# Local attention, attention experts and channel mix in one kernel: attention of one batch and experts of the preceding one put into one block

## The chip, the cores and the metric

The kernel runs on one core of one Trainium2 chip. The metric is the device time of one execution in microseconds (us), the median of several runs.

## The reference

Three layers follow one another on B = 4 batches of S = 576 tokens (32 global ones, then 512 local ones), D = 512 features. All data are fp32.

```python
# 1. attention, 8 heads of 64: global tokens see all, local ones the globals and 32 tokens to either side
out_g = sm(scale * q_g @ [k_g, k_l].T) @ [v_g, v_l]
out_l = sm([scale * q_l @ k_g.T, where(|i - j| <= 32, scale * q_l @ k_l.T, -1e9)]) @ [v_g, v_l]
# x: (B, 576, 512), the heads side by side

# 2. four causal attention experts, each token weighs its two best
logits = x @ w_gate                       # (B, 576, 4), softmax over the top 2 -> w
out += mask_e * w_e * (softmax(causal(scale * (x @ wq[e]) @ (x @ wk[e]).T)) @ (x @ wv[e]) @ wo[e])

# 3. channel mix with the token before
xk = mu_k * x + (1 - mu_k) * x_prev       # x_prev: x one token later, zero at the start of a batch
xr = mu_r * x + (1 - mu_r) * x_prev
out = sigmoid(xr @ w_r) * (relu(xk @ w_k) ** 2 @ w_v)
```

## The kernel before, in words

All matmuls of the experts and of the mix run as three passes (`three_passes`, L39 to L47): each operand is kept as a high and a low half (weights and x alike), and high by low, low by high and high by high are added in PSUM. A high half is a copy on ACT, a low half a subtraction on POOL or DVE. x is kept with features on partitions.

The program is three blocks, one after another, with a barrier of all engines between them.

`attention_phase` (L100) works through 12 units per batch: for each half (four heads) four local units (two heads, 256 tokens each) and a global unit of two parts. In step i PE turns the probabilities of unit i-3 (L426), turns keys, queries or globals that are due (L353 to L376), turns the result of unit i-6 back (L462), weighs V for unit i-4 (L440, L449) and scores unit i (L410, for globals L398 and L401). DVE adds the mask (L619), takes maxima (L623), normalises (L645 to L652) and copies keys (L592); ACT takes exponentials (L530), copies turned probabilities (L538), queries (L514) and outputs (L553). Each kind of tile has PSUM banks of its own: `ps_T`, `ps_S`, `ps_P`, `ps_O`, `ps_X`. Every engine takes its steps in the order of the code, batch after batch. SP loads Q, K (L252), globals (L247) and V (L261 to L264), and copies V to shifted places (L273), each behind the buffer that must be free. Behind the first batch's loads it loads the experts' weights (L284 to L292); ACT (L572) and POOL split them in 16 pieces, from step 6 of batch 0 on (`SPLIT_FROM = 6`).

`moe_phase` (L702) works through 9 units per batch: two pairs of experts by four row blocks of 128 tokens, and one for the last 32 tokens. PE scores a unit (L905 to L921), turns its probabilities one unit later (L933, L939), weighs the values two units later (L954, L967), with projections and outputs in between. DVE takes the maxima (L1221), ACT the exponentials (L1067), POOL multiplies by the inverse sum and the gate's share (L1334, L1342). The outputs of batch b-1 are computed among the units of batch b and stored in a second tensor, `xD` (L1084); DVE then turns x and xD into "token before" and "difference" (`keep_step`, L1252 and L1254). In the first batch the weights of the mix, w_k and w_r, are loaded and split in 24 halves. After the last batch a tail computes the remaining outputs and the first hidden chunks.

`channel_mix_phase` (L1366) takes nine chunks of 256 tokens: hidden layer (w_k), square, receptance (w_r), value layer (w_v). w_v is loaded inside this block (L1435) into five places and split by ACT (L1505), POOL (L1539) and DVE (L1572). DVE mixes a chunk with four instructions for each of k and r (L1551).

```python
                    last = nc.vector.scalar_tensor_tensor(out=mixed[:, which, d, 0:n], in0=step_tok[:, d, at],
                                                              scalar=mu[:, which, d:d + 1], in1=before_tok[:, d, at],
                                                              op0=ALU.mult, op1=ALU.add)
```

Of the kernel before, what the change touches and what calls it, by code (L numbers as in the profile page):

```python
# [16 lines left out]
FP32 = mybir.dt.float32  # L17
# [5 lines left out]
P = 128  # L23
# [11 lines left out]
def due(b, n):  # L35

    return n > 0 or not isinstance(b, int) or b > 0


# [8 lines left out]


def project_qk(nc, keep, out, kind, ep, half):  # L50

    wh, wl = (keep.WQH, keep.WQL) if kind == 0 else (keep.WKH, keep.WKL)
    sl, xs = slice(P * ep, P * ep + P), slice(HALF * half, HALF * half + HALF)
    three_passes(nc, out, [(wh[:, c, sl], wl[:, c, sl], keep.XH[:, c, xs], keep.XL[:, c, xs])
                           for c in range(DC)]).then_inc(keep.qk_done, 1)


def keep_q(nc, keep, src, ep, half):

    if half == 1:  # L60
        for k in range(2):
            rows = slice(64 * k, 64 * k + 64)
            nc.scalar.activation(keep.QX[rows, ep, k, :], src[rows, HALF - SG:HALF], ACT.Copy, scale=SCALE)
    nc.scalar.activation(keep.QTm[:, ep, HALF * half:HALF * half + HALF], src, ACT.Copy, scale=SCALE).then_inc(keep.q_kept, 1)


def keep_k(nc, keep, src, ep, half):
    nc.vector.tensor_copy(keep.KTm[:, ep, HALF * half:HALF * half + HALF], src).then_inc(keep.k_kept, 1)
# [31 lines left out]
def attention_phase(nc, keep, q_l, k_l, v_l, q_g, k_g, v_g, moe_wq, moe_wk, moe_wv, moe_w_gate, moe_wo):  # L100

    xT, ident, identb = keep.xT, keep.ident, keep.identb
    UH, UB = 6, 12
    NW, VD = 14, DH + 1
    STRING = 22 * SG
    ql_h, kl_h, vl_h = (a.rearrange("b h s d -> (b h) s d") for a in (q_l, k_l, v_l))
    qg_h, kg_h, vg_h = (a.rearrange("b h s d -> (b h) s d") for a in (q_g, k_g, v_g))  # L110

    def window(s):

        c, kind = divmod(min(max(s, 1), 14) - 1, 3)
        return 4 * c + (0, 2, 3)[kind], (0, 5, 10)[kind] + c

    with ExitStack() as stack:
        m = Memory(nc, stack)

        QKn = m.sbuf("QKn", [P, 2, 2, 4, 4, DH])  # L120
        Gn = m.sbuf("Gn", [SG, 2, 2, 4, DH])
        VW = m.sbuf("VW", [P, 2, NW, 4, VD])
        QT = m.sbuf("QT", [P, 2, SL])
        KS = m.sbuf("KS", [P, 4, STRING])
        GT = m.sbuf("GT", [P, 2, 2, SG])
        GQ = m.sbuf("GQ", [P, 2, 2, 2, SG])
        probs = m.sbuf("probs", [P, 4, 2, 2, P])
        probs_g = m.sbuf("probs_g", [P, 6, P])
        PTs = m.sbuf("PTs", [P, 2, 4, P])
        xn = m.sbuf("xn", [P, 2, 2, P])  # L130
        nmax = m.sbuf("nmax", [P, 4, 4])
        nmax_g = m.sbuf("nmax_g", [P, 3])
        den = m.sbuf("den", [P, 2, 4])
        rinv = m.sbuf("rinv", [P, 2, 4])
        mask = m.sbuf("mask", [P, 4, 4, SG], BF16)
        above = m.sbuf("above", [P, 4, SG], BF16)
        below = m.sbuf("below", [P, 4, SG], BF16)
        zerob = m.sbuf("zerob", [P, SG], BF16)
        ones = m.sbuf("ones", [P, 6, SG])
        raw_qk = m.sbuf("raw_qk", [P, 2, DC, 4, DH])  # L140
        raw_v = m.sbuf("raw_v", [P, DC, 4 * DH + 4])
        raw_o = m.sbuf("raw_o", [P, 2, D])

        ps_T = m.psum("ps_T", [P, 512])
        ps_S = m.psum("ps_S", [P, 2, 512])
        ps_P = m.psum("ps_P", [P, 2, 512])
        ps_O = m.psum("ps_O", [P, 2, 512])
        ps_X = m.psum("ps_X", [P, 512])
# [554 lines left out]

# [947 lines left out]
```

## Time and profile before

| what | value |
| --- | --- |
| median of 3 runs | 654.04 us (651.9 to 656.6) |
| span of the profiled execution | 654.1 us |
| PE busy | 578.7 us, 88% of the span |
| DVE busy | 321.4 us, 49% |
| ACT busy | 276.8 us, 42% |
| POOL busy | 96.3 us, 15% |
| attention block | 0 to 186 us |
| experts' block | 186 to 409.5 us |
| channel mix | 409.8 us to the end |

Busy time is that of the engine's own instructions in this one execution; PE is TensorE's matmuls. The profiled span and the median of the runs are the same to 0.1 us. The boundaries of the blocks are read from the timeline, at the last instruction of one and the first of the next.

### The profile page before, as it was taken

To read this page: it belongs to the slowest core of one execution; us is meant where nothing else is said; L and a number is where in the kernel's file an instruction comes from. 1 tells how busy PE (TensorE), PEld (TensorE's weight loads), DVE (VectorE), ACT (ScalarE), POOL (GpSimd) and SP (SyncE) were. 2 spreads that over 40 slices of the span, in tenths; PEclk is the share of its full clock that TensorE was granted. 3 is DMA by queue.
4 is the path that set the end of the run, shared out by engine and by line. 5 is a ranking of instruction groups with operands and counts; after the bars stand their busy time and mean duration, and the time that the engine had idled before them with its cause. 6 is when DMAs were issued, how large, how long until landed. Compare 5 with 4: busy or idle time off the path is not lost. (4 is left out here: it accounts for less than half of the span.)

```text
span 654.1 us, 16023 instructions
## 1 busy us (share of the span) xinstructions
PE 578.7 (88%) x6100; PEld 478.2 (73%) x6100; DVE 321.4 (49%) x807; ACT 276.8 (42%) x733; POOL 96.3 (15%) x189
## 2 busy tenths in 40 slices
PE   5718976896898899989989979799999999999998
PEld 3516654674685598779759749688989899898986
DVE  5424756575625435634653684754435344343412
ACT  3409756585645534533544453534133141322301
POOL 2006100010036412221232331300000000000000
PEclk9976989798999699989999998999999999999999
DMA  6697576766022100000000000400000000000000
GB/s 150 153 214 159 116 166 159 172 153 156 3 67 80 33 2 2 2 1 0 0 1 17 2 1 2 130 33 1 32 16 16 32 0 32 0 32 16 17 33 16
DMA packets 75409, 36.23 MB, mean 55 GB/s; under 512 B 68320, under 2 KB 68320, under 8 KB 75360
## 3 DMA queue, kind: packets, MB, share of 16 engines
q1 hardware_dynamic: 75360, 35.56, 22.0%
q8 instruction: 33, 0.54, 0.4%
q14 instruction: 16, 0.13, 0.1%
HBM read 21.77 MB, written 4.46 MB: 40 GB/s over the span
## 5 line engine op out<-in xcount | busy, mean ns | idle before, releaser
L44 PE MATMUL ps_H<-XH,w_kL 128*128 128x256 f32 (+1 forms) x288 | 81.5, 283 | 1.2 <-ACT square L1514 1.2
L1514 ACT ACTIVATE square<-ps_H 128x512 f32<-128x512 f32 (+1 forms) x36 | 20.5, 573 | 143.7 <-PE ps_H L46 141.6
L46 PE MATMUL ps_H<-XH,w_kH 128*128 128x256 f32 (+1 forms) x288 | 81.0, 281 | 0.0
L45 PE MATMUL ps_H<-XL,w_kH 128*128 128x256 f32 (+1 forms) x288 | 81.0, 281 | 0.0
L44 PEld LDWEIGHTS ps_H<-XH,w_kL 128*128 128x128 f32 x288 | 54.8, 190 | 2.1 <-ACT square L1514 1.4
L44 PE MATMUL ps_V<-w_vH,HL 128*128 128x512 f32 x136 | 53.8, 396 | 2.1 <-DVE HL L1566 2.1
L45 PEld LDWEIGHTS ps_H<-XL,w_kH 128*128 128x128 f32 x288 | 54.9, 190 | 0.4
L46 PEld LDWEIGHTS ps_H<-XH,w_kH 128*128 128x128 f32 x288 | 54.8, 190 | 0.0
L45 PE MATMUL ps_V<-w_vL,HH 128*128 128x512 f32 x136 | 53.7, 395 | 0.0
L46 PE MATMUL ps_V<-w_vH,HH 128*128 128x512 f32 x136 | 53.5, 394 | 0.0
L1582 DVE TENSOR_TENSOR square<-square 128x512 f32<-128x512 f32 (+1 forms) x36 | 24.4, 680 | 45.3 <-ACT square L1514 45.3
L1067 ACT ACTIVATE probs_m<-ps_H,nmax_m 128x128 f32<-128x128 f32 (+3 forms) x64 | 33.2, 523 | 31.0 <-DVE nmax_m L1221 30.9
L1599 DVE TENSOR_TENSOR gate<-ps_V,gate 128x512 f32<-128x512 f32 x17 | 11.8, 692 | 64.5 <-PE ps_V L46 64.5
L530 ACT ACTIVATE probs<-probs,nmax 128x128 f32<-128x128 f32 x128 | 40.7, 392 | 4.9 <-DVE nmax L623 4.9
L619 DVE TENSOR_TENSOR probs<-ps_S,mask 128x512 f32<-128x512 f32 x32 | 22.1, 691 | 40.9 <-PE ps_S L410 40.8
L538 ACT ACTIVATE PTs<-ps_P 128x512 f32<-128x512 f32 (+1 forms) x48 | 26.8, 559 | 34.5 <-PE ps_P L426 34.2
L1342 POOL TENSOR_SCALAR probs_m<-probs_m,rinv_m,coef 128x128 f32<-128x128 f32 (+3 forms) x64 | 39.2, 622 | 0.0
L449 PE MATMUL ps_O<-VW,PTs 128*32 128x65 f32 x1024 | 22.7, 233 | 15.8 <-DMA VW<-VW 14.9
L462 PE MATMUL ps_X<-ident,xn 128*128 128x128 f32 x72 | 15.8, 294 | 22.8 <-ACT xT L553 19.0
L449 PEld LDWEIGHTS ps_O<-VW,PTs 128*32 128x32 f32 x1024 | 17.5, 116 | 22.2 <-issue 20.7
L1221 DVE TENSOR_REDUCE nmax_m<-ps_H 128x1 f32<-128x128 f32 (+3 forms) x64 | 28.4, 484 | 10.9 <-PE ps_H L921 10.7
L44 PEld LDWEIGHTS ps_V<-w_vH,HL 128*128 128x128 f32 x136 | 25.9, 190 | 8.2 <-DVE HL L1566 2.6
(238 smaller groups left out, 1435.9 us busy)
## 6 DMA issues: line engine op xcount, KB each, us to landing
out_dram<-gate SPq DMA_DIRECT2D x17, 256.0 KB, 2.0
QKn<-in_k_l_dram SPq DMA_DIRECT2D x32, 128.0 KB, 2.6
QKn<-in_q_l_dram SPq DMA_DIRECT2D x32, 128.0 KB, 2.8
VW<-in_v_l_dram SPq DMA_DIRECT2D x40, 96.0 KB, 2.1
VW<-VW SPq DMA_DIRECT2D x24, 130.0 KB, 3.7
VW<-VW SPq DMA_DIRECT2D x8, 325.0 KB, 3.6
VW<-VW SPq DMA_DIRECT2D x8, 260.0 KB, 3.9
raw_b<-in_moe_w_k_dram SPq DMA_DIRECT2D x8, 256.0 KB, 2.8
```

The source lines that it names most:

```text
L44: nc.tensor.matmul(out, al, bh, start=(starts and k == 0), stop=False)
L45: nc.tensor.matmul(out, ah, bl, start=False, stop=False)
L46: last = nc.tensor.matmul(out, ah, bh, start=False, stop=(ends and k == n - 1))
L449: last = nc.tensor.matmul(out[SG * k:SG * k + SG, at:at + VD], PTs[:, u % 2, 2 * r + n, SG * k:SG * k + SG], VW[:, hf, w, 2 * (pair % 2) + ...
L530: last = nc.scalar.activation(pr, pr, ACT.Exp, bias=nmax[:, place(u), at:at + 1])
L538: nc.scalar.activation(PTs[:, u % 2, 0:n, :].rearrange("p j q -> p (j q)"), ps_P[:, u % 2, 0:P * n], ACT.Copy).then_inc(pt_kept, 1)
L619: nc.vector.tensor_tensor(pr, ps_S[:, :, 0:2 * P].rearrange("p r (n k) -> p r n k", n=2), mask[:, 2 * t:2 * t + 2, :, :].rearrange("p n a ...
L1067: nc.scalar.activation(probs[:, slot, r, 0:n], ps_S[:, r, 0:n], ACT.Exp, bias=nmax[:, slot, r:r + 1], accum_out=den[:, slot, r:r + 1]).the ...
L1221: nc.vector.tensor_reduce(nmax[:, slot, r:r + 1], ps_S[:, r, 0:n], AX.X, ALU.max, negate=True).then_inc(maxed, 1)
L1342: last = nc.gpsimd.tensor_scalar(pr, pr, rinv[:, slot, r:r + 1], coef[:, i, 2 * ep + r:2 * ep + r + 1], ALU.mult, ALU.mult)
L1514: nc.scalar.activation(square[:, g % 2, 0:2 * n], ps_H[:, g % 2, 0:2 * n], ACT.Relu).then_inc(relued, 1)
L1582: nc.vector.tensor_tensor(square[:, g % 2, 0:2 * n], square[:, g % 2, 0:2 * n], square[:, g % 2, 0:2 * n], ALU.mult).then_inc(squared, 1)
```

## The change

The three blocks become: `attention_and_experts`, `last_experts` and `channel_mix_phase`. All loops are written out (no loop on the engines' sequencers).

- The shared block has 53 steps. Steps 0 to 16 are attention alone: batch 0 and five steps of batch 1. From step 17 on, 36 steps hold a unit of attention (batches 1 to 3) and a slot of the experts (batches 0 to 2, 12 slots each) side by side. The lags of the attention are 2, 3 and 4 steps, before 3, 4 and 6. A unit of the experts is scored in slot s, turned at the end of slot s+1, weighed in slot s+2; slots 0, 1, 3, 4 hold projections, 2 the values, 5 to 8 two outputs each, 9 to 11 neither.
- In a shared step one PSUM bank (`bank_A`) holds turned probabilities, turned keys, queries or globals, and turned-back outputs in turn; one pair (`bank_U`) holds the attention's scores, its weighed values and the experts' turned probabilities in turn.
- Q and K lie in a ring of three pairs. The experts' weights are loaded behind the first two pairs of batch 1, into memory that the experts use later (`scratch`), and split from step 9 on, two pieces a step.
- The experts' outputs overwrite x in place (`xP`, with one zero column ahead). `xD` and `keep_step` are gone; `mix` makes the token difference itself, one subtraction of 128 x 4 x 256 a chunk and, where a batch begins inside a chunk, one more small instruction.
- The last batch's experts have a block of their own, in which w_k and w_r are split in 12 pieces of 512 columns, one a slot; the raw w_v is loaded there.

```diff
-                def step(b, i):
-                    turn_at(b, i, G_AT, turn_global)
-                    stage(b, i, TURN, turn_probs)
...
-                    stage(b, i, BACK, turn_back)
...
-                    stage(b, i, WEIGH, weigh)
-                    if i < UB:
-                        scores(b, i)
...
+                for t in range(STEPS):
+                    at.turn_probs(t)
+                    if not shared(t):
+                        at.turn(t)
+                        at.turn_back(t)
+                        at.weigh(t)
+                        at.scores(t)
+                        continue
+                    b, s = slot_of(t)
+                    ex.scores(b, s)
+                    at.weigh(t)
+                    ex.first(b, s)
+                    at.turn(t)
+                    ex.weigh(b, s)
+                    at.scores(t)
+                    at.turn_back(t)
+                    ex.second(b, s)
+                    ex.turn_probs(b, s, t)
...
+                    b, s = slot_of(t)
+                    ex.gate_ranks(b, s)
+                    ex.maxima(b, s)
+                    at.norm(t)
+                    ex.gate_shares(b, s)
+                    ex.keep_keys(b, s, 0)
+                    at.keep_keys(t)
+                    ex.y_low(b, s)
+                    at.maxima(t)
+                    ex.invert(b, s)
+                    ex.keep_keys(b, s, 1)
+                    at.split_lo(t)
+                    ex.keep_probs(b, s)
...
-                def keep_step(b, dc):
...
-                    nc.vector.tensor_copy(xT[:, dc, b - 1, 1:S], xD[:, dc, b - 1, 0:S - 1]).then_inc(prev_kept, 1)
-                    dve.wait_ge(prev_kept, 4 * b - 4 + dc + 1)
-                    nc.vector.tensor_tensor(xD[:, dc, b - 1, :], xD[:, dc, b - 1, :], xT[:, dc, b - 1, :],
-                                            ALU.subtract).then_inc(step_kept, 1)
...
+def mix(nc, dve, keep, c, which, n, done):
...
+    if which == 0:
+        nc.vector.tensor_tensor(keep.step[:, :, 0:n], xP[:, :, at + 1:at + 1 + n], xP[:, :, at:at + n], ALU.subtract).then_inc(keep.stepped, 1)
+        dve.wait_ge(keep.stepped, c + 1)
+    for d in range(DC):
+        last = nc.vector.scalar_tensor_tensor(out=mixed[:, which, d, 0:n], in0=keep.step[:, d, 0:n], scalar=mu[:, which, d:d + 1],
+                                              in1=xP[:, d, at:at + n], op0=ALU.mult, op1=ALU.add)
...
+                for f in range(8):
+                    sp.dma_start(keep.raw_v[:, f, :], w_v[P * f:P * f + P, :]).then_inc(keep.v_raw_loaded[f], 16)
```

On PE, before, a step of an attention batch (turning probabilities, turning queries or keys, turning back, weighing, scoring) reads so, each tile in its own bank:

```order
L426 MATMUL ps_P<-ident,probs 128x128 x4
L368 MATMUL ps_T<-ident,QKn 128x128 x4
L462 MATMUL ps_X<-ident,xn 128x128 x2
L449 MATMUL ps_O<-VW,PTs 32x65 x16
L410 MATMUL ps_S<-KS,QT 32x128 x16
```

On PE, now, the same kind of step in the shared block (slot 11 of the first batch of experts, with the scores of a global unit; `scratch` is the experts' probabilities, values and turned probabilities):

```order
L491 MATMUL bank_A<-ident,probs 128x128 x4
L857 MATMUL bank_S<-causal,identb 128x128 x2
L860 MATMUL bank_S<-KTm,QTm 128x512 x2
L525 MATMUL bank_U<-VW,PTs 32x65 x16
L425 MATMUL bank_A<-ident,QKn 128x128 x4
L920 MATMUL bank_Y<-scratch 64x128 x4
L457 MATMUL bank_U<-KS,GQ 64x480 x2
L460 MATMUL bank_U<-KS,GQ 64x64 x2
L541 MATMUL bank_A<-ident,xn 128x128 x2
L887 MATMUL bank_U<-ident,scratch 128x128 x6
```

The experts' scores, weighing (L920) and turning (L887) now stand between the attention's pieces, and the attention's five pieces use two banks, `bank_A` and `bank_U`, of which the latter is also the experts' for turning.

On SP, before, the copies of V of the first batch are followed at once by the experts' weights, and then by batch 1:

```order
L273 DMA VW<-VW 32x1040 x3
L273 DMA VW<-VW 64x1040
L284 DMA raw_qk<-in_moe_wq_dram 128x4x64 x4
L284 DMA raw_qk<-in_moe_wk_dram 128x4x64 x4
L287 DMA raw_v<-in_moe_wv_dram 128x4x64 x4
L289 DMA raw_v<-in_moe_w_gate_dram 128x4x4
L292 DMA raw_o<-in_moe_wo_dram 128x512 x2
L294 UNCONDITIONAL_BRANCH
```

On SP, now, the weights stand behind the globals of batch 1's first half and behind two of its pairs of heads; the rows show the second of these pairs:

```order
L271 DMA QKn<-in_k_l_dram 128x4x64 x2
L271 DMA QKn<-in_q_l_dram 128x4x64 x2
L299 DMA scratch<-in_moe_wq_dram 128x4x64 x4
L299 DMA scratch<-in_moe_wk_dram 128x4x64 x4
L301 DMA scratch<-in_moe_wv_dram 128x4x64 x4
L302 DMA scratch<-in_moe_w_gate_dram 128x4x4
L304 DMA scratch<-in_moe_wo_dram 128x512 x2
```

Two loads of globals and four more of the first pair stand ahead of these rows, behind the same copies of V: ten DMAs that came after the weights before.

## Rows read from the trace of the kernel before

**Rows 1.** Windows by stage: window, us, each engine's busy time (instructions), PE clock, DMA share, GB/s.

```profile
35.90:51.20 15.30, 0.00 (x0) 0.00 (x1) 1.68 (x5) 3.54 (x11) 2.09 (x3) 0.61 0.98 211
...
127.00:164.00 37.00, 29.52 (x736) 21.51 (x738) 25.53 (x68) 25.91 (x76) 2.29 (x4) 0.95 0.69 159
...
285.30:338.50 53.20, 49.87 (x423) 40.97 (x421) 26.78 (x81) 23.71 (x74) 11.24 (x26) 0.97 0.00 0
```

**Rows 2.** Waits of PE, whole span: tile and line, releaser: us, times, longest.

```profile
PE ps_X L462 <- ACT xT L553: 19.0, 8, 15.5
PE ps_O L449 <- DMA VW<-VW: 14.9, 3, 5.4
...
PE ps_Pm L939 <- POOL probs_m L1342: 4.4, 6, 1.3
...
PE ps_V L44 <- DVE HL L1566: 2.1, 1, 2.1
```

**Rows 3.** Timeline of SP: start, us, instruction (issue of DMAs), around the weights.

```profile
28.91 0.48 SPq L264 DMA_DIRECT2D VW<-in_v_l_dram  x1
31.06 4.05 SPq L273 DMA_DIRECT2D VW<-VW  x6
...
35.16 2.90 SPq L284 DMA_DIRECT2D raw_qk<-in_moe_wq_dram  x4
...
43.67 1.02 SPq L292 DMA_DIRECT2D raw_o<-in_moe_wo_dram  x2
```

**Rows 4.** Timeline of ACT, first split of a weight, with the idle time before it.

```profile
47.66 1.03 ACT L572 ACTIVATE WQH<-raw_qk 128x256 fp32r<-128x256 f32 x3 [15.39 <-DMA raw_o<-in_moe_wo_dram]
```

**Rows 5.** Groups by form, 122 to 147 us (attention): busy us, mean ns, idle before.

```profile
L530 ACT ACTIVATE probs<-probs,nmax 128x128 f32<-128x128 f32 x28 | 8.9, 394 | 1.2 <-DVE nmax L623 1.2
L619 DVE TENSOR_TENSOR probs<-ps_S,mask 128x512 f32<-128x512 f32 x8 | 5.5, 691 | 5.1 <-PE ps_S L410 5.1
...
L623 DVE TENSOR_REDUCE nmax<-probs 128x4 f32<-128x512 f32 x7 | 4.8, 686 | 0.2
L538 ACT ACTIVATE PTs<-ps_P 128x512 f32<-128x512 f32 x8 | 4.8, 596 | 3.5 <-PE ps_P L426 3.5
...
L652 DVE TENSOR_TENSOR xn<-ps_O,rinv 128x256 f32<-128x256 f32 x7 | 3.0, 424 | 0.2
...
L592 DVE COPY KS<-ps_T 128x480 f32<-128x480 f32 x3 | 2.0, 654 | 0.2 <-PE ps_T L368 0.2
```

**Rows 6.** Timeline of PE: the turning back that opens each half of a batch.

```profile
120.42 0.42 PE L462 MATMUL ps_X<-ident,xn 128*128 128x128 f32 x1
...
135.35 0.27 PE L462 MATMUL ps_X<-ident,xn 128*128 128x128 f32 x1
```

**Rows 7.** Groups by form, 231.3 to 338.5 us (experts), widest unit.

```profile
L1067 ACT ACTIVATE probs_m<-ps_H,nmax_m 128x512 f32<-128x512 f32 x9 | 6.1, 682 | 5.8 <-DVE nmax_m L1221 5.8
L1342 POOL TENSOR_SCALAR probs_m<-probs_m,rinv_m,coef 128x512 f32<-128x512 f32 x8 | 6.1, 768 | 0.0
...
L1221 DVE TENSOR_REDUCE nmax_m<-ps_H 128x1 f32<-128x512 f32 x8 | 5.2, 687 | 2.9 <-PE ps_H L921 2.9
```

**Rows 8.** Timeline, all engines, at the boundary between experts and channel mix.

```profile
408.76 0.73 DVE L1254 TENSOR_TENSOR xD<-xD,xT 128x544 f32<-128x544 f32 x1
...
409.76 1.28 SPq L1435 DMA_DIRECT2D raw_c<-in_moe_w_v_dram  x3
```

**Rows 9.** Timeline of DVE in the first chunk of the channel mix.

```profile
415.19 0.69 DVE L1572 TENSOR_TENSOR w_vL<-raw_c,w_vH 128x512 fp32r<-128x512 f32 x1 [2.69 <-ACT w_vH L1505]
...
418.20 1.78 DVE L1572 TENSOR_TENSOR w_vL<-gate,w_vH 128x512 fp32r<-128x512 f32 x1
```

**Rows 10.** Timeline of PE after an idle stretch in the attention.

```profile
90.27 0.19 PE L353 MATMUL ps_T<-zerob,identb 128*128 128x32 bf16 x1 [3.24 <-DMA Gn<-in_k_g_dram]
...
90.89 1.11 PE L426 MATMUL ps_P<-ident,probs 128*128 128x128 f32 x4
...
93.98 0.66 PE L426 MATMUL ps_P<-ident,probs 128*128 128x128 f32 x4
```

More of the change, by code:

```diff
@@ new lines, in _ @@
+                pe.wait_ge(a.dve_set, 1)
+                at.turn(-1)
+                pe.wait_ge(a.dve_set, 3)
+                for t in range(STEPS):
+                    at.turn_probs(t)
+                    if not shared(t):
+                        at.turn(t)
[13 more added lines that the diff above has]
+                    ex.turn_probs(b, s, t)
@@ new lines, in last_experts @@
+def last_experts(nc, keep, e, mu_k, mu_r, w_k, w_r, w_v):
+    a, last = keep.attention, B - 1
+    pieces = [(w_k[P * c:P * c + P, n:n + 512], keep.w_kH[:, c, n:n + 512], keep.w_kL[:, c, n:n + 512])
+              for c in range(DC) for n in (0, 512)]
+    pieces += [(w_r[P * c:P * c + P, :], keep.WRH[:, c, :], keep.WRL[:, c, :]) for c in range(DC)]
+    NRAW = 4
+    mix_hi = [keep.XH[:, :, FIRST * n:FIRST * n + FIRST] for n in range(2)]
+    mix_lo = [keep.XL[:, :, FIRST * n:FIRST * n + FIRST] for n in range(2)]
+    MIX_AT, HIGH_AT, LOW_AT = (5, 7), (6, 8), (7, 9)
@@ L825, in moe_phase @@
[L825 to L839 removed]
+        raw = m.sbuf("raw_b", [P, NRAW, 512])
@@ L1012, in _ @@
-                run(pe, batch, tail)
+                ex = experts_tensor(nc, pe, keep, a, e)
+                for s in range(SLOTS):
+                    ex.scores(last, s)
+                    ex.first(last, s)
+                    ex.weigh(last, s)
+                    ex.second(last, s)
+                    ex.turn_probs(last, s, None)
+                ex.weigh(B, 0)
+                pe.wait_ge(keep.mix_lo, 1)
+                pe.wait_ge(w_lo, len(pieces))
+                pe.wait_ge(e.exped, 2 * MIXED * B)
@@ L1363, in _, with channel_mix_phase @@
-                run(pool, batch, lambda b: None)
-def channel_mix_phase(nc, keep, w_v, out):
-    T, CH, FF = B * S, 256, 1024
+                ex = experts_pool(nc, pool, keep, e)
+                for s in range(SLOTS):
+                    ex.scale(last, s)
+                    src, hi, lo = pieces[s]
+                    pool.wait_ge(w_hi, s + 1)
+                    nc.gpsimd.tensor_tensor(lo, raw[:, s % NRAW, :], hi, ALU.subtract).then_inc(w_lo, 1)
+def channel_mix_phase(nc, keep, e, out):
+    T, CH, FF = B * S, FIRST, 1024
@@ L1501, in square_hi @@
                                          ACT.Copy).then_inc(h_hi, 1)
-                def weight_hi(k):
-                    act.wait_ge(raw_loaded[k % RAW], 16 * (k // RAW + 1))
-                    nc.scalar.activation(PIECES[k][0], place[k % RAW], ACT.Copy).then_inc(w_hi, 1)
-                def chunk(c):
-                    first = isinstance(c, int) and c == 0
+                for c in range(NC):
                     n = size(c)
```

2331 lines of the change are left out of this document (1172 added, 1159 removed).

## Prediction

> **What bounds the kernel now.** I read the windows by stage first, then the list of what TensorE (PE) waited for, then the timelines of SP, ACT and PE around the longest wait, last the groups of instructions by form.
>
> The windows [rows 1] show three regimes. Between 35.90 and 51.20 us PE does nothing while the DMA engines are 98% busy at 211 GB/s. A warm attention batch (127 to 164) takes 37.00 us with PE busy 29.52, DVE 25.53, ACT 25.91: no engine is full, they wait for each other. A batch of the experts (285.3 to 338.5) takes 53.20 with PE busy 49.87, DVE 26.78, ACT 23.71: PE bounds it. From 338.5 to the end at 654.1 PE is nearly full. PE's waits [rows 2] agree: 19.0 us under the turning back (L462), 15.5 of them in one piece, which is the hole at 36 to 51; 14.9 us for the copies of V; 4.4 us for POOL's scaling.
>
> The hole's cause is on SP and ACT. SP issues the experts' weights only after the copies of V, from 35.16 to 44.69 [rows 3]; ACT, which works in order, stands 15.39 us at the first split and starts it at 47.66 [rows 4]. Behind it stand the attention's copies and exponentials.
>
> **The change, part by part.** I work against the profiled span, 654.1, which equals the median of the runs (654.04) to 0.1 us. New time = A (17 steps of attention alone) + B (36 shared steps) + C (the new block boundary) + D (last batch of experts and the channel mix).
>
> *A.* The hole stays. ACT reaches the first split (now step 9, before 6) around 40 us by its pieces, and the weights come later than before: ten more DMAs stand ahead of them, at 0.51 us each (1.02 for two, [rows 3]), so +5.1. Of the pause of 1.7 us before the V copies (28.91 + 0.48 to 31.06, [rows 3]) the loads of another pair now fill some 1.2. 47.66 + 5.1 - 1.2 = 51.6. From there ACT's own sum sets the end of step 16: 16 splits at 0.36 (three in 1.03, [rows 4]) 5.8; seven copies of turned probabilities at 0.60 or less 3.85; exponentials of five local units at 1.27 (4 x 0.32, L530) and a global one at 0.93, 7.3; copies of outputs, queries and globals and the four upper halves of x, 6.7 by their rows ([rows 5] has the two largest groups). That is 23.6. Scaling ACT's busy 25.91 per batch of 12 units to seven steps gives 15.1, plus the splits 20.9: the lower bound. After the hole the granted clock of PE is 1.2 of 2.4 GHz for a while (mean 0.61 over that window, [rows 1]) and PE bounds about one step; I add 2.6. A = 51.6 + 23.6 + 2.6 = 78 (75 to 81).
>
> *B.* Two kinds of work now share each step, so PE's dense sum comes first. Half an attention batch, from one turning back to the same one of the next half, is 135.35 - 120.42 = 14.93 us [rows 6], with about 1.3 of gaps: 13.6, or 27.3 a batch. The experts are 49.87 busy [rows 1]; the sum of the distances between starts, without the modelled tails, is 47.7; I take 48.8. Together 76.1 a batch, 6.3 a step. The first of the three has no outputs to compute (-6.2, 48 matmuls of about 0.13) and lagging pieces that don't exist yet (-2.7); the last has the attention drained in its last five steps (-8.4). Dense and with no wait: 211 for the three.
>
> Waits come from two sources. First, banks: in a shared step one PSUM bank carries turned probabilities, turned keys or queries, and turned-back x in turn, and another pair carries the attention's scores, its results and the experts' turned probabilities. PE may write the next only when ACT or DVE has read the last. Between two such uses PE has 0.6 to 1.5 us of projections, outputs or weighing, which covers a copy of 0.60 (L538) or an add of 0.69 (L619, [rows 5]) with its hand-over of 0.1 to 0.2 in steps 0 to 8 of 12, but not in steps 9 to 11, which have no projection and no output. Second, DVE's and ACT's order: DVE ends step 11 with maxima of a global unit (2.0), two halves of x (1.4), a key copy (0.84, L592 and a short one) and the experts' pair of maxima (1.3, L1221, [rows 7]), about 9.5 us after the step begins, where PE has 5.5 to 7; so the weighing of step 0 waits about 2.2. ACT in step 6 has 4.6 us in front of the copy that the turning back waits for: about 1.4 to 1.8. Steps 9, 10 and 11: 1.2, 1.2, 1.5. The rest 0.3 or less each. Sum 9.5 a batch. So 67.2 + 10.0 = 77.2 for the first batch (its halves of x come late as well), 76.1 + 9.5 = 85.6 for the second, 67.7 + 5.6 = 73.3 for the third, in which five steps have no attention: B = 236, 6.56 a step; its ends are 211 with no wait and 262 by a rival below.
>
> The wait for POOL's scaling [rows 2] gets no shorter by its own time (0.77 for 128x512, twice, [rows 7]), but the experts turn a unit at the end of the step after the one that scores it; a step is now 6.6 us, and that covers two maxima 1.4, two exponentials 1.5, the inverse 0.35 and the scaling 1.75: 5.0 for the widest unit.
>
> *C.* Shared block to last block is a full barrier. The last scores' chain through DVE, ACT and POOL ends some 6 us after PE began them while PE has 2.5 us left: 3.5, and 0.3 to 0.5 for the boundary (DVE ends at 409.49, SP issues at 409.76, [rows 8]). C = 4. A step less wait, from 0 to 6, is the range.
>
> *D.* Before, the last batch and the mix ran from 338.5 to 654.1: 315.6. The experts' last batch now splits twelve pieces of w_k and w_r, two more on ACT than PE hid, and the last POOL difference stands ahead of the first hidden layer: +2 to +3.5. Against it, the token difference is gone from the block's end (0.73 at 408.76, [rows 8]), -0.5, and W_v is loaded earlier. Before, DVE's lower half of a piece of W_v takes 0.69 alone (415.19) and 1.78 beside POOL's (418.20) [rows 9]; loading earlier moves the start but not that, so at most the 2.1 us that PE waits there (ps_V, [rows 2]) comes back: -1.5. The difference made in the mix costs DVE about 1.4 us (1024 columns, by 0.73 for the 544 of [rows 8]) a chunk of some 28, in which it is under half busy: 0, and if that cover were gone nine times 1.4 = 13. D = 315.6 + 1.5 = 317 (313 to 321).
>
> The Trainium skill, "SBUF — State Buffer", section Who interferes with whom, says that a DVE instruction with two SBUF inputs contends with a GpSimd instruction that reads SBUF. The trace agrees by the pair 0.69 and 1.78 us; by that rule the gain from the early load of W_v is capped, as taken above.
>
> Sum: 78 + 236 + 4 + 317 = **635**, 19 less than before (-2.9%). The gain is the waits of the attention alone (7.5 a batch, plus its part of 14.9 for V), less what the banks give back.
>
> **The rivals.** *Waits vanish (17%).* The scheduler's neighbours always cover each other: B = 211, and the time 610. For it: DVE's 25.53 + 26.78 = 52.3 and ACT's 49.6 are far under 76 a batch [rows 1]. Against it: steps 9 to 11.
>
> *The bank pair sets every step (12%).* One round through it is serial: the attention weighs (0.60), DVE normalises (0.82, of which L652 is 0.42), PE scores (0.60), DVE adds the mask (0.69), PE turns the experts' probabilities (0.66, as the four at 93.98 [rows 10]), DVE and ACT copy them (0.56), and the next weighing; six hand-overs 0.9. That is 4.8 [rows 5]. DVE's other work lies inside the round when it stands in front in its order: experts' maxima 1.0, the attention's reduction 0.69 (L623), inverse 0.34, a third of a key copy 0.3. All of it makes 7.1, with hand-overs of 0.25 7.6. From a mean step of 7.08 the change gives nothing. At 7.3: B = 262, the time 661, slower. For it: DVE is the engine in four of six links; against it: half of that other work falls while PE does its projections.
>
> The Trainium skill, "Perfetto Trace Analysis", section Optimization Strategy, says that interleaving two regimes with different contended engines can improve, and that consistent bubbles can mean too few PSUM or SBUF buffers. The trace bears out the first by [rows 1]; the second speaks for this rival, and by it the time is 661.
>
> *The clock.* After 3.24 us idle PE's four transposes took 1.11 instead of 0.66 (90.89 against 93.98, [rows 10]); each such drop costs about 1.8 us. If the waits of steps 9 to 0 bring one drop a batch, +5; if they bring one every two steps, +32, and the case above is reached. *The change doesn't do what it says:* that the hole goes. It doesn't, by A; if it did, 12 less.
>
> **How the numbers follow.** Chances: my sum 0.61, waits vanish 0.17, bank round 0.12, clock 0.05, hole shorter 0.05. Range 608 to 658: the lower end takes in the dense case, the upper one ends just under the bank round; about one in ten is left out above, fewer below. A measurement of this kernel can tell about 1% from no change. Faster by over 1% means under 647.5, a mean step under 6.90: 0.78. Slower by over 1% means over 660.6, above 7.26: 0.10, two thirds of the bank round and some of the clock. Between: 0.12.
>
> **What would show it.** Right: a hole in PE of about 12 us that ends near 52; step 17 near 78; 36 steps of 6.3 to 6.9 with PE's waits at steps 9 to 0, for DVE and ACT; the last block from 318 on, the mix's time a chunk unchanged. Wrong: PE waits of a microsecond in most shared steps for the bank pair, a mean step over 7.1, a granted clock under 0.9 there; or no hole at 40; or a mix in which PE waits for DVE.

## The result, and the profile after

The changed kernel takes 648.85 us (median of 20 runs, 644.41 to 653.22) against 651.81 us before (20 runs, 649.75 to 657.11); the ratio is 0.9943, 95% interval 0.9919 to 0.9967. That is faster by 0.6%, where 2.9% was forecast: 3 us in place of 19, and under the 1% that the forecast called distinguishable. 648.85 lies inside the range of 608 to 658.

The profiled execution has a span of 644.4 us and took 646.07. A time is thus 1.7 us above its span, and this execution was 2.8 us under the median of its kernel. By the same 1.7 the profiled execution of before took about 655.8, an estimate, 4 us above the median of its 20 runs. So 9.7 us between the two spans stand for 3 us between the medians, and the equality of span and median on which the prediction was built was chance.

The windows by stage of the profiled execution after, columns as in [rows 1]; the stages are the attention alone, the three shared batches, the last experts and the rest (the 4.34 us of the boundary, 314.56 to 318.90, have no line):

```profile
0.00:75.76 75.76, 51.38 (x973) 36.50 (x973) 39.09 (x125) 42.10 (x119) 17.77 (x41) 0.93 0.74 171
75.76:159.60 83.84, 70.62 (x1073) 54.82 (x1073) 47.19 (x142) 44.19 (x135) 14.73 (x29) 0.96 0.41 94
159.60:244.94 85.34, 77.35 (x1159) 62.25 (x1158) 47.02 (x140) 47.95 (x144) 15.89 (x30) 0.98 0.28 65
244.94:314.56 69.62, 66.50 (x914) 53.74 (x912) 36.73 (x114) 38.45 (x114) 14.22 (x27) 1.00 0.01 2
318.90:403.75 84.85, 74.11 (x560) 61.12 (x560) 32.96 (x84) 34.32 (x96) 29.29 (x38) 0.88 0.20 63
403.75:644.40 240.65, 236.75 (x1428) 210.69 (x1428) 115.32 (x187) 68.05 (x113) 5.74 (x4) 1.00 0.05 19
```

The same last two stages of the kernel before, cut at the same instructions (from the first projection of the last batch, from PE's first matmul after the block boundary):

```profile
338.50:410.40 71.90, 65.89 (x560) 56.29 (x560) 37.76 (x102) 30.61 (x90) 19.02 (x36) 0.98 0.02 5
410.40:654.10 243.70, 238.39 (x1428) 211.81 (x1428) 104.32 (x173) 68.54 (x113) 5.86 (x4) 0.99 0.08 27
```

Here is the loss. PE runs the same 560 matmuls in the stage of the last experts, but is busy 74.11 us with them and not 65.89, at a mean granted clock of 0.88 and not 0.98; and it idles 10.7 us and not 6.0. The stage is 12.95 us longer in this pair of traces; in the traces of two runs below that leave this block as it is (the mask first, and the fill in slot 9) it takes 80.9 and 82.8 us, 9 to 11 longer. The channel mix is 3.05 shorter, with DVE 11 us busier, 10.2 of them by the token difference, and PE none the worse; another trace of the old mix, with the full clock all through, takes 242.1, so about 1.6 of the 3.05 are a drop of the clock in the trace above. Up to 318.9 the sum came out as forecast, 318.9 against 318, but with luck: three traces of runs below, whose code is the same up to there, reach this point at 321.2, 321.4 and 324.5.

PE's waits over the whole span, as in [rows 2]:

```profile
PE bank_U L887 <- DVE probs L687: 7.1, 5, 2.5
PE bank_S L491 <- ACT probs L590: 7.0, 4, 3.9
...
PE bank_W L39 <- PEq L1228: 4.3, 1, 4.3
...
PE bank_S L844 <- ACT scratch L1012: 2.8, 1, 2.8
```

The 15.5 us of before are gone from the list; the longest are now the block boundary (4.3), the weights' wait (3.9), two of 3.2 in the first 23 us, one in the last block (2.8, L844) and two of 2.5 us for the attention's mask in the shared block (L887). The first split on ACT and the weights on SP, answering to [rows 3] and [rows 4]:

```profile
38.23 2.96 SPq L299 DMA_DIRECT2D scratch<-in_moe_wq_dram  x4
...
47.93 1.17 SPq L304 DMA_DIRECT2D scratch<-in_moe_wo_dram  x2
```

```profile
46.85 0.44 ACT L615 ACTIVATE xP<-bank_W 64x64 f32<-64x64 f32 x2
51.73 0.72 ACT L635 ACTIVATE WQH<-scratch 128x256 fp32r<-128x256 f32 x2 [4.45 <-DMA scratch<-in_moe_wo_dram]
```

The weights come when forecast (51.6), but ACT arrives at 47.3 and not at 40. The hole on ACT shrank from 15.4 to 4.5 us: the first split stands in step 9 and no longer in step 6, so ACT has more of the attention to do before it.

What makes the wait of 2.8 us in the last block, from the timeline of all engines there (slots 5 to 7):

```profile
348.94 1.24 DVE L1331 TENSOR_TENSOR step<-xP 128x1024 f32<-128x1024 f32 x1
...
350.22 3.00 DVE L1334 SCALAR_TENSOR_TENSOR mixed<-step,mu,xP 128x256 f32<-128x256 f32 x4
...
350.69 1.46 POOL L1459 TENSOR_TENSOR w_kL<-raw_b,w_kH 128x512 fp32r<-128x512 f32 x1
...
353.14 1.28 DVE L1150 TENSOR_REDUCE nmax_m<-bank_S 128x1 f32<-128x512 f32 x2
354.19 0.69 ACT L1012 ACTIVATE scratch<-bank_S,nmax_m 128x512 f32<-128x512 f32 x1 [4.69 <-DVE nmax_m L1150]
...
355.70 0.19 PE L844 MATMUL bank_S<-causal,identb 128*128 128x32 bf16 x1 [2.81 <-ACT scratch L1012]
```

DVE makes the token difference and mixes half of the first chunk in one lump of 4.2 us, while POOL subtracts a piece of w_k beside it; the maxima of slot 6, whose scores were done before 350, stand behind the lump; ACT idles 4.69 us for them, PE 2.81 for ACT. What the clock then does, in windows of the same execution:

```profile
353.00:357.00 4.00, 1.30 (x6) 0.44 (x6) 2.22 (x6) 2.81 (x8) 0.88 (x2) 0.99 0.26 68
357.00:363.00 6.00, 6.00 (x28) 3.71 (x28) 1.27 (x5) 2.40 (x7) 2.94 (x5) 0.50 0.13 45
378.00:390.00 12.00, 9.08 (x51) 6.49 (x50) 2.99 (x8) 3.58 (x10) 6.37 (x9) 0.64 0.00 0
```

After the wait PE is busy for six microseconds without a gap, at 1.2 GHz; from 378 to 390 it is busy for 9.08 of 12 us, at a mean clock of 0.64.

### The profile page after: what moved, and what is told of

Same layout as the page of the kernel before. It is cut to its first block and busy times, and to the rows that moved or that the text cites. A ratio compares the mean times of both kernels' runs of the same rounds, so it can differ in the third digit from the quotient of the medians.

```text
span 644.4 us, 15116 instructions
## 1 busy us (share of the span) xinstructions
PE 576.7 (90%) x6100; PEld 479.1 (74%) x6100; DVE 320.4 (50%) x791; ACT 276.2 (43%) x721; POOL 100.2 (16%) x172
## 5 line engine op out<-in xcount | busy, mean ns | idle before, releaser
L39 PE MATMUL bank_S<-XH,w_kL 128*128 128x256 f32 (+1 forms) x288 | 81.7, 284 | 2.1 <-issue 1.1
L40 PE MATMUL bank_S<-XL,w_kH 128*128 128x256 f32 (+1 forms) x288 | 81.2, 282 | 0.0
L41 PE MATMUL bank_S<-XH,w_kH 128*128 128x256 f32 (+1 forms) x288 | 81.2, 282 | 0.0
L39 PEld LDWEIGHTS bank_S<-XH,w_kL 128*128 128x128 f32 x288 | 55.0, 191 | 3.1 <-issue 1.6
L40 PEld LDWEIGHTS bank_S<-XL,w_kH 128*128 128x128 f32 x288 | 55.0, 191 | 0.4
L41 PEld LDWEIGHTS bank_S<-XH,w_kH 128*128 128x128 f32 x288 | 55.0, 191 | 0.0
L39 PE MATMUL bank_W<-w_vH,HL 128*128 128x512 f32 x136 | 53.1, 391 | 0.7 <-DVE HL L1608 0.7
L40 PE MATMUL bank_W<-w_vL,HH 128*128 128x512 f32 x136 | 53.0, 390 | 0.0
L41 PE MATMUL bank_W<-w_vH,HH 128*128 128x512 f32 x136 | 53.0, 390 | 0.0
L1215 POOL TENSOR_SCALAR scratch<-scratch,rinv_m,coef 128x128 f32<-128x128 f32 (+3 forms) x64 | 41.8, 663 | 0.0
L1150 DVE TENSOR_REDUCE nmax_m<-bank_S 128x1 f32<-128x128 f32 (+3 forms) x64 | 28.3, 484 | 15.4 <-PE bank_S L860 15.0
L887 PE MATMUL bank_U<-ident,scratch 128*128 128x128 f32 x160 | 25.1, 291 | 11.2 <-DVE probs L687 7.1
```

The costliest lines, as they stand in the source:

```text
L39: nc.tensor.matmul(out, al, bh, start=(starts and k == 0), stop=False)
L40: nc.tensor.matmul(out, ah, bl, start=False, stop=False)
L41: last = nc.tensor.matmul(out, ah, bh, start=False, stop=(ends and k == n - 1))
L887: last = nc.tensor.transpose(ps_P[:, r, P * j:P * j + P], e.probs[:, u % 2, r, P * j:P * j + P], keep.ident[:])
L1150: nc.vector.tensor_reduce(e.nmax[:, slot, r:r + 1], ps_S[:, r, 0:n], AX.X, ALU.max, negate=True).then_inc(e.maxed, 1)
L1215: last = nc.gpsimd.tensor_scalar(pr, pr, rinv[:, slot, r:r + 1], e.coef[:, i, 2 * ep + r:2 * ep + r + 1], ALU.mult, ALU.mult)
```

## The experiments

Four theories for the loss. Theory 1: the mixing in lumps, which the change moved from single instructions (before, L1269 in units 2 to 8) into two lumps. Theory 2: w_k and w_r, now split on ACT and POOL during the last batch. Theory 3: slots 9 to 11 of the last block have neither projections nor outputs. Theory 4: a wait in slot 9 of the shared block. All times below stand beside the kernel before on the same chip (651.6 to 653.2), and are told against the changed kernel's 648.85, whose own before was 651.81. By the ratios to before, the gains over the changed kernel come out up to 1.3 us larger or smaller.

**The lumps moved to slots 1 and 2.**

```diff
-    MIX_AT, HIGH_AT, LOW_AT = (5, 7), (6, 8), (7, 9)
+    MIX_AT, HIGH_AT, LOW_AT = (1, 2), (6, 8), (7, 9)
```

> The changed kernel lost about 12.8 us in the block of the last experts (84.0 us from 318.8 to 402.8 in its trace, 71.2 before), of which some 8 are PE at half clock and some 4.6 more idle time. Theory 1 (lumps): DVE mixes the first chunk in two lumps (4.2 us in slot 5, 2.7 in slot 7) that stand ahead of the maxima of the next slot; PE waits 2.8 and 1.6 us for the exponentials behind them, and its clock falls to half after the first. Here the lumps stand in slots 1 and 2, where PE has dense projections. By theory 1 the wait of 2.8 us and the half clock at 356 to 364 go: the block 6 to 8 us shorter, the time about 642. By theory 2 (the splits of w_k and w_r on ACT and POOL delay the chain in slots 5 to 11) within 2 us of the changed kernel, 648.9. By theory 3 (slots 9 to 11 have neither projections nor outputs to cover the chain) the waits at 356 go but those from 375 to 390 stay: 645 to 646.

641.02 us (6 runs), ratio to before 0.9821 (0.9786 to 0.9856): 7.8 less, as theory 1 had it. In its trace the last block takes 75.2 us and not 84.85; the lumps are also shorter where they stand now (1.67 us for each four mixing instructions, not 3.00 and 2.68). Its scores of slot 7 (L844) begin at 358.7 with no wait, and the windows around them and over slots 10 and 11 read:

```profile
357.00:363.00 6.00, 6.00 (x47) 3.73 (x43) 1.90 (x7) 4.24 (x10) 2.97 (x4) 1.00 0.20 49
...
374.00:386.00 12.00, 7.20 (x48) 4.49 (x49) 4.50 (x11) 4.39 (x12) 8.39 (x11) 0.86 0.20 77
```

PE does 47 matmuls in six microseconds at full clock where it did 28 at half. Slots 10 and 11 (the second row) keep idle time, 4.8 of 12 us, at a mean clock of 0.86; that would be theory 3's part.

**The weights' splits moved to slots 0 to 3.**

```diff
-                    act.wait_ge(raw_loaded[s % NRAW], 16 * (s // NRAW + 1))
-                    nc.scalar.activation(pieces[s][1], raw[:, s % NRAW, :], ACT.Copy).then_inc(w_hi, 1)
+                    for n in range(3 * s, min(3 * s + 3, len(pieces))):
+                        act.wait_ge(raw_loaded[n % NRAW], 16 * (n // NRAW + 1))
+                        nc.scalar.activation(pieces[n][1], raw[:, n % NRAW, :], ACT.Copy).then_inc(w_hi, 1)
```

(The same loop on POOL.)

> The twelve pieces of w_k and w_r are split three a slot in slots 0 to 3 of the last block, not one a slot in 0 to 11; the lumps stay where they are. Theory 1 (lumps): the wait of 2.8 us in slot 7 stays, within 2 us of the changed kernel, 648.9. Theory 2 (splits): the waits for POOL and ACT in slots 9 to 11 go with their half clock, 5 to 8 us less, about 642. Theory 3 (no cover): 0 to 2 less.

645.45 us (639.67 to 648.27), ratio 0.9891 (0.9845 to 0.9938): 3.4 less, between the two forecasts, and not clear of the noise, since the changed kernel's interval (0.9919 to 0.9967) overlaps. The block takes 78.7 us in its trace and the wait at L844 falls from 2.8 to 1.4, though the lumps stay where they are. But the first lump is shorter:

```profile
354.56 1.43 DVE L1331 TENSOR_TENSOR step<-xP 128x1024 f32<-128x1024 f32 x1
356.02 1.67 DVE L1334 SCALAR_TENSOR_TENSOR mixed<-step,mu,xP 128x256 f32<-128x256 f32 x4
```

The four mixing instructions take 1.67 us and not 3.00. POOL's last subtraction ends at 352.2 here, ahead of them; in the changed kernel one ran beside each lump (from 350.69 and from 366.18), and the four took 3.00 and 2.68. So the splits act on the lump's length, 1.3 us here, which is about what the wait lost. Whether they are a cost of their own is tested below.

**PE kept busy where it waited.** At the end of the shared block and in slots 7 to 11 of the last one PE turns the identity into a free bank.

```diff
+                pe.wait_ge(a.x_kept, 10 * B)
+                for _ in range(34):
+                    nc.tensor.transpose(keep.bank_A[:, 0:P], keep.ident[:], keep.ident[:])
...
+                FILL = {7: 22, 9: 14, 10: 10, 11: 10}
                 for s in range(SLOTS):
+                    for _ in range(FILL.get(s, 0)):
+                        nc.tensor.transpose(keep.bank_A[:, 0:P], keep.ident[:], keep.ident[:])
                     ex.scores(last, s)
...
```

> PE turns the identity into a bank that nobody uses wherever it idled at the end of the shared block (34 times) and in the last block (68 times in slots 7 to 11), about 0.12 us each at full clock; nothing else is changed. If PE at half clock after idle time is most of the loss (theories 1 to 3 agree on the waits, not on the clock), the hidden layers and weighings at 385 to 390 and the scores at 356 to 360 run at full clock: 6 to 9 us less, about 641. If the chain through DVE, ACT and POOL sets the pace there whatever PE's clock is, 0 to 2 less, or up to 3 more where the turns stand in the way.

642.78 us, ratio 0.9844 (0.9809 to 0.9878): 6.1 less, though no engine's work was moved or shortened and 112 useless turns were added (78 in the last block, ten more than the expectation counts; those in slot 10 behind its weighing and those behind slot 11 are left out above). So the half clock behind the waits is a large part of the loss. It isn't all of it: in the trace of this run the block has a mean clock of 0.98 and not 0.88, and still takes 79.5 us, 7.6 more than the 71.9 of before; the lumps there take as long as in the changed kernel (2.99 and 2.68 us for four).

**The lumps in the kernel before.**

```diff
-        MIX_AT = {2: ((0, 0),), 3: ((0, 1), (0, 2)), 4: ((0, 3),), 6: ((1, 0),), 7: ((1, 1), (1, 2)), 8: ((1, 3),)}
+        MIX_AT = {4: ((0, 0), (0, 1), (0, 2), (0, 3)), 7: ((1, 0), (1, 1), (1, 2), (1, 3))}
```

> The kernel before, with its mixing of the first chunk in two lumps of four instructions (in units 4 and 7 of the last batch) in place of single ones spread over units 2 to 8. By theory 1 it becomes slower by 3 to 7 us (655 to 659 against 651.8), with a wait of PE of 1 to 3 us behind each lump and a lower clock after it. By theories 2 and 3 it stays within 1 us of the kernel before.

651.13 us (12 runs) against 651.86, ratio 0.9977 (0.9947 to 1.0007): no cost. Theory 1 in its bare form, that a lump of mixing costs wherever it stands, falls. The reading that is left, argued from the two traces, is that it costs where nothing of PE's covers the chain behind it: the old schedule has nine units a batch, with longer stretches of other work about them, and its lumps are shorter, having no difference to make and no subtraction of POOL beside the mixing:

```profile
371.68 1.67 DVE L1269 SCALAR_TENSOR_TENSOR raw_b<-xD,mu,xT 128x256 f32<-128x256 f32 x4
```

Which of these counts most was not separated. The trace of this run also shows what an execution can differ by with the code unchanged: it reached the last batch at 334.9 us, [rows 1] at 338.5.

**The mask ahead of the experts' lower half in slot 9 of the shared block.** The timeline of all engines in the changed kernel, slot 9 of the first batch:

```profile
142.17 0.67 PE L469 MATMUL bank_U<-KS,QT 64*32 64x128 f32 x32
...
143.06 0.59 ACT L1020 ACTIVATE YH<-bank_Y 128x512 fp32r<-128x512 f32 x1
...
143.68 0.69 DVE L1173 TENSOR_TENSOR YL<-bank_Y,YH 128x512 fp32r<-128x512 f32 x1 [2.33 <-ACT YH L1020]
...
144.42 0.68 DVE L687 TENSOR_TENSOR probs<-bank_U,mask 128x512 f32<-128x512 f32 x1
...
145.36 0.66 PE L887 MATMUL bank_U<-ident,scratch 128*128 128x128 f32 x2 [2.52 <-DVE probs L687]
```

DVE idles 2.33 us for ACT and then makes the lower half, while the scores for the mask add lie ready from 142.8. The edit puts the add first (in slot 2 of the later batches too, the other slot that has a lower half):

```diff
-                    ex.y_low(b, s)
                     at.maxima(t)
                     ex.invert(b, s)
+                    ex.y_low(b, s)
```

> In slot 9 of a shared step DVE waits 2.3 us for ACT's upper half of the experts' result (L1020) and only then, after 0.9 us for the lower half, adds the attention's mask (L687), whose scores lay ready; PE waits 2.5 us for it, in two of the three batches, and its clock falls to half for 4 us in one execution and for 12 to 14 in others. Here the mask and the maxima come first, the lower half behind them; nothing else is changed. Theory 4 (that wait and the half clock behind it take back a part of the shared block's gain): two waits of 2.5 us less and two stretches at half clock of 4 to 14 us (2 to 7 us each) less, together 6 to 15: about 639 against the changed kernel's 648.9. The rival, that the bank pair's round sets the pace whatever DVE's order is: the wait turns up one step later, 0 to 2 less.

640.81 us, ratio 0.9814 (0.9782 to 0.9846): 8.0 less. The two waits are 1.06 us in its trace and no longer 2.52. Theory 4 holds, and the stage itself says so: the first two shared batches together take 169.2 to 174.7 us in the five traces with the lower half first (the changed kernel and four runs of this section) and 162.7 to 167.0 in the five with the mask first (this run and the four below that keep its order); the means lie 8.0 apart. The shorter waits alone make 2.9 of that. The rest stands beside a higher clock: its mean over those two batches is 0.91 to 0.97 in the former five and 0.96 to 0.99 in the latter.

**The wait in slot 9 left, but filled.**

```diff
+                    if s == 9 and b < 2:
+                        pe.wait_ge(e.k_kept, 4 * b + 4)
...
+                        for _ in range(20):
+                            nc.tensor.transpose(keep.bank_W[:, 0, 0:P], keep.ident[:], keep.ident[:])
                     ex.turn_probs(b, s, t)
```

> The wait of 2.5 us in slot 9 stays, but PE turns the identity 20 times into a free bank while it lasts (2.4 us), in the first two batches. It separates the clock from the wait: if half clock after the wait costs 2 to 7 us each time, 4 to 10 less than the changed kernel, 639 to 645. If the wait itself is the cost, no change, 648 to 650.

641.63 us, ratio 0.9832 (0.979 to 0.9873): 7.2 less with the wait in place. The size rests on the medians: the traced execution took 645.46, near the longest of its six, and its first two shared batches take 169.2 us, as in the changed kernel's trace and 3 to 6 less than in the other four of that code. What the clock costs there shows in windows 144 to 146, 146 to 150 and 150 to 158 of three executions whose code up to there is the same but for the fill. The changed kernel:

```profile
144.00:146.00 2.00, 0.64 (x3) 0.67 (x4) 1.93 (x6) 0.00 (x0) 0.00 (x0) 0.82 0.58 130
146.00:150.00 4.00, 4.00 (x52) 2.39 (x50) 1.60 (x6) 2.67 (x9) 1.27 (x3) 0.66 0.45 100
150.00:158.00 8.00, 6.40 (x105) 4.00 (x101) 5.15 (x15) 6.15 (x20) 2.04 (x4) 1.00 0.80 189
```

The kernel with the lumps moved, which is the same program up to 318 us:

```profile
144.00:146.00 2.00, 0.62 (x3) 0.65 (x4) 1.93 (x6) 0.00 (x0) 0.00 (x0) 0.58 0.57 128
146.00:150.00 4.00, 4.00 (x46) 2.46 (x45) 1.58 (x6) 2.65 (x9) 1.26 (x3) 0.50 0.35 79
150.00:158.00 8.00, 7.35 (x87) 4.54 (x86) 3.29 (x9) 4.83 (x16) 2.03 (x4) 0.50 0.79 187
```

The kernel with the fill:

```profile
144.00:146.00 2.00, 1.82 (x17) 1.61 (x16) 1.72 (x4) 0.33 (x2) 0.00 (x0) 1.00 0.56 127
146.00:150.00 4.00, 3.53 (x79) 2.50 (x85) 2.53 (x9) 3.46 (x12) 1.27 (x3) 1.00 0.33 74
```

The first two wait alike to 0.02 us; in one the clock is back at 150, in the other it is still at half at 158. The latter begins the next batch's first shared step 2.8 us later (162.37 against 159.60). So one wait of 2.5 us has two prices, and which one is paid differs between executions of one program: of the five traces with this wait, the changed kernel's has the short drop and the other four the long one.

**Both moves in the last block.** The edits of the first two experiments.

> Lumps in slots 1 and 2 and three pieces of w_k and w_r a slot in slots 0 to 3, both moves together. If the splits have a cost of their own in slots 9 to 11 (theory 2 beside theory 1), 2 to 4 us less than the lumps' move alone: 637 to 639. If their 3.4 us were the lumps' consequences seen from another side, the same as the lumps' move alone, 641, or slower, because DVE, ACT and POOL then have all of it in slots 1 to 3: up to 644.

643.9 us (637.59 to 647.6), ratio 0.985 (0.9799 to 0.9901): not better than the lumps' move alone (641.02), and its block is 76.3 us against 75.2. The expectation's last branch, all of it at once in slots 1 to 3, went up to 644, and the trace shows that crowding: with subtractions of POOL in a row beside it (six, from 329.0 to 337.9), the first lump's mixing takes

```profile
333.93 4.65 DVE L1334 SCALAR_TENSOR_TENSOR mixed<-step,mu,xP 128x256 f32<-128x256 f32 x4
```

where it takes 1.67 with the lumps moved alone. So the two moves work on the same stretch from two sides, and a cost of the splits of their own does not show.

**The lumps' move and the mask first.**

> Lumps in slots 1 and 2, and the lower half of the experts' result behind the mask in the shared block: theories 1 and 4 together, at different places. If they are independent, the sum of both gains: 7.8 from the lumps and 6 to 15 from the order, 627 to 635. If the clock's drops only move to the next wait, 636 to 640.

634.46 us (633.27 to 636.53), ratio 0.9729 (0.9697 to 0.976): 14.4 less, of 15.9 for the two apart. The 1.5 between are within the noise, so the two gains add up as far as it shows.

**The same, and PE kept busy at the boundary and in slots 10 and 11.** The 34 turns at the shared block's end as in the third experiment, and in the last block:

```diff
                     ex.first(last, s)
+                    for _ in range({10: 6, 11: 10}.get(s, 0)):
+                        nc.tensor.transpose(keep.bank_A[:, 0:P], keep.ident[:], keep.ident[:])
                     ex.weigh(last, s)
+                    for _ in range(13 if s == 10 else 0):
+                        nc.tensor.transpose(keep.bank_A[:, 0:P], keep.ident[:], keep.ident[:])
                     ex.second(last, s)
...
+                for _ in range(12):
+                    nc.tensor.transpose(keep.bank_A[:, 0:P], keep.ident[:], keep.ident[:])
                 ex.weigh(B, 0)
```

> The version with both moves (634.5), and PE turns the identity into a free bank 34 times at the end of the shared block, where it waits 4.3 us at the boundary, and 41 times in slots 10 and 11 of the last block. If half clock after those waits is what is left of the last block's excess (its trace shows half clock at 315 to 318, 366 to 369 and 372 to 379), 4 to 6 us less: 629 to 630. If the chain through POOL sets slots 10 and 11 at any clock, 1 to 2 less, 633.

630.71 us (5 runs), ratio 0.968 (0.9658 to 0.9702): 3.8 less than without (3.2 by the ratios), and the best version of this study. Windows at the boundary and in the last slots, without the fill and with it:

```profile
315.00:318.00 3.00, 3.00 (x20) 2.43 (x19) 0.00 (x0) 0.40 (x1) 0.00 (x0) 0.54 0.73 253
366.00:369.00 3.00, 3.00 (x14) 1.17 (x13) 1.56 (x3) 0.63 (x2) 2.71 (x4) 0.50 0.00 0
```

```profile
315.00:318.00 3.00, 3.00 (x31) 2.68 (x30) 0.00 (x0) 0.40 (x1) 0.00 (x0) 1.00 0.89 264
366.00:369.00 3.00, 3.00 (x31) 2.66 (x30) 1.99 (x5) 2.00 (x6) 2.26 (x4) 1.00 0.00 0
```

The last block is 72.2 us and no longer 77.4, as long as before the change (71.9; 70.1 in the trace of the lumps in the kernel before), though the splits of w_k and w_r are in it.

**W_v loaded in the channel mix, as before.** In the version with both moves; the loads stand at the head of SP's work in the mix.

```diff
-                for f in range(8):
-                    sp.dma_start(keep.raw_v[:, f, :], w_v[P * f:P * f + P, :]).then_inc(keep.v_raw_loaded[f], 16)
...
             def _(sp):
+                for f in range(8):
+                    sp.dma_start(keep.raw_v[:, f, :], w_v[P * f:P * f + P, :]).then_inc(keep.v_raw_loaded[f], 16)
                 for c in range(NC):
```

> The version with both moves (634.5), but W_v is loaded in the block of the channel mix, as before the change, not in the block ahead of it. It prices that part of the change: the mix (from PE's second hidden group to the end) took 242.1 and 243.7 us in two traces of the kernel before and 240.3 to 240.6 in eight of the changed one. Predicted: 1.5 us back, 636; by those traces 1.7 to 3.3, 636 to 638. If the token difference in the mix costs time that the early load hides, the mix would now exceed 243.7 and the time 638.

635.67 us against 634.46: 1.2 back, in medians whose ranges overlap. The stage settles it: the mix takes 241.6 us in the trace and not 240.4 (240.3 to 240.6 in the ten traces with the early load; PE's wait for DVE's lower half, L39, is 1.7 and not 0.4). The early load is worth about 1.2, forecast 1.5; the token difference costs the mix nothing that shows.

**The experts' weights ahead of batch 1, as before,** again in the version with both moves.

```diff
     copy_v(0, 1)
+    load_weights()
     for b in range(1, B):
...
-        if b == 1:
-            load_weights()
```

> The version with both moves (634.5), with the experts' weights loaded directly behind the copies of V, ahead of batch 1, as before the change: ten DMAs fewer in front of them. By the prediction's working the weights land 5.1 us earlier (47 in place of 52). ACT arrives at the first split at 47 to 48 by the changed kernel's trace, so its wait of 4.5 us and PE's of 4 to 6 go, but the globals and pairs of batch 1, which PE needs from step 9 on, come 8 to 9 us later: if they are then what is late, 0 to 2 more; if not, 3 to 5 less, 630.

635.2 us (631.78 to 638.5) against 634.46: no gain. PE's waits up to 80 us, without the edit:

```profile
PE bank_S L491 <- ACT probs L590: 9.4, 4, 5.9
PE bank_W L541 <- DVE xn L720: 6.0, 6, 1.6
PE bank_S L412 <- DMA Gn<-in_k_g_dram: 4.1, 1, 4.1
```

and with it (line numbers one lower):

```profile
PE bank_W L540 <- DVE xn L719: 7.0, 7, 1.6
PE bank_S L411 <- DMA Gn<-in_k_g_dram: 5.8, 2, 3.7
...
PE bank_S L490 <- ACT probs L589: 3.0, 3, 1.1
```

The wait for ACT shrinks by 6.4 us. Of the two waits for globals the longer is at 22.7 us in both versions (4.1 and 3.7); the new one is batch 1's, which one branch of the expectation had:

```profile
47.04 0.21 PE L411 MATMUL bank_S<-zerob,identb 128*128 128x32 bf16 x1 [2.09 <-DMA Gn<-in_k_g_dram]
```

Step 17 starts 2.0 us earlier for it (75.2 against 77.2), but step 19 at 91.4 to 91.5 in both: between them the mean clock is 0.89 with the edit and 1.00 without, so the traces do not tell what the earlier weights would be worth at one clock.

## Why the prediction was right or wrong

The direction was right; the size, 19 us for 3, was not. Of the 16 between them 9.4 stand in the four terms (644.4 in the trace for 635), 4.5 in that the median time lies that far above this trace's span (1.7 and 2.8, above), and 2.2 in the base (654.04 from three runs, 651.81 from 20). Point by point:

- *A = 78:* 75.8. The weights' time (51.6, measured 51.73) and the sum behind it held; that ACT would wait there from 40 on did not (47.3), and the wait was 4.5 and not 12. The sum didn't depend on it.
- *B = 236:* 238.8, but by parts that cancel: 83.8, 85.3 and 69.6 against 77.2, 85.6 and 73.3. The first batch lost 6.6, in which it ran partly at half clock (mean 0.96, and 0.57 from 80 to 84 us); the last, with the attention drained, waited less than thought. "Steps 9, 10 and 11: 1.2, 1.2, 1.5" failed for step 9: the hand-overs of the banks were priced, not that DVE would stand 2.3 us at an instruction that waits for ACT while its next one was ready. It measured 2.5 in each of two batches, and with the clock 8.0 for both (7.2 by the fill alone). The trace flatters here: the first two batches, forecast 162.8, took 169.2 in it and 172.1 to 174.7 in four others of the same code. With the mask first they took 162.7 to 167.0.
- *C = 4:* 4.3, without the half clock after it.
- *D = 317:* 325.5. With step 9 of B this is the step that failed. "The difference made in the mix costs DVE about 1.4 us a chunk ... 0" is right for eight chunks, but the first chunk is mixed in the last experts' block, and there difference and mixing became lumps of 4.2 and 2.7 us ahead of the maxima. That term was missing. The subtractions of w_k on POOL were priced by themselves, and not for what they do to a lump beside them: 3.00 and 2.68 us for four instructions that take 1.67 alone, though the pair of [rows 9], 0.69 and 1.78, was used to cap the gain of W_v. In the trace the stage lost 12.95 us of block less 3.05 of mix; the lumps' move returned 7.8, and with PE kept busy behind it the block is as long as before. The +2 to +3.5 for the splits does not show as a cost of their own. (The terms that D lists come to 0 to +1.5, of which it took the upper end.)
- *The clock* stood as a rival with 0.05 and "+5 for one drop a batch". As mechanism it was right and as price too low: [rows 10] gave 1.8 us for a drop of 3.7 us (90.27 to 93.98), where here the drop in slot 9 lasted 3.4 us in one trace and 13.7 in four, half of which is lost where PE is busy, and waits of 2.5 us brought it.
- *The base.* The span of before was taken for the median; that execution was about 4 us over the median by the estimate above, and the terms were worked out from its rows, so part of the forecast gain was not there to have.
- *Waits vanish* and *the bank pair sets every step*: neither came; the mean shared step is 6.6 us up to the end of PE's work in step 52, forecast 6.56.

On the rule of the Trainium skill that the prediction cites ("Perfetto Trace Analysis", section Optimization Strategy): that interleaving can help is borne out. The attention and three batches of experts took 338.5 and 334.9 us in two traces before, with the split of w_k and w_r in them, and 318.9 to 324.5 in four after, without it. That consistent bubbles can mean too few buffers is not what the repeated wait of slot 9 shows, since a change of order on DVE took 1.46 of its 2.52 us with the same banks. With these two orders put right, the same design takes 634.5 us, 0.5 from the forecast; part of that agreement is luck, since the base was too high.

## What to carry to other kernels

When work is moved into a block that fills PE less, list for each in-order engine what stands ahead of the short link that PE waits for (a maximum, a mask add), and put lumps where PE has long dense stretches; a lump that was free under one schedule isn't under another. Ask too what POOL does beside a lump of DVE. Price a wait of PE at its own length plus a stretch at half clock behind it, and take that price as a spread, not a number. The 20 runs of one kernel lie 7 to 9 us apart here, and two traces of the same code were 3.6 to 5.6 us apart at the same instruction, so the difference of two spans isn't the difference of two kernels; one stage over several traces tells more.

## What the runs showed of the hardware

- One wait of PE of 2.52 us, which ended at 145.36 and 145.38 us in two executions of the same instructions, came with 3.4 us at half clock in one (windows 144 to 150 above, 0.82 and 0.66) and at least 13.7 in the other (0.58 and twice 0.50 up to 158).
- A wait of 1.06 us in slot 9, left when the mask was put first (it ended at 145.07), also had a granted clock of 0.66 behind it (146 to 150 us of that run's trace).
- Useless turns of the identity (20 of them take 2.40 us in slot 9) put into PE's waits made the kernel 3.8 to 7.2 us faster by the medians, with no work taken away.
- Four mixing instructions on DVE (128x256, two SBUF inputs) take 1.67 us with no subtraction of POOL beside them (four traces), 2.68 to 3.00 beside one, and 4.65 beside several in a row.
- The 20 runs of the changed kernel lie between 644.4 and 653.2 us with mean granted clocks between 0.944 and 0.970; the three shortest have 0.962 to 0.965, the three longest 0.944 to 0.952.
